# Rebuilding the first stage of a recurrence-and-MLP kernel: state copies on ScalarE, three score banks, later weight splitting, loads without zeros

## The diff under test

All of it acts in tile 0's recurrence and in the first MLP tile. (1) The first states, which have nothing to be added to, are copied out of PSUM by ScalarE instead of updated by VectorE. (2) Scores rotate over three PSUM banks (the third is an MLP bank that is still free), and TensorE issues the first part of a unit two units ahead instead of one. (3) VectorE's hats are split in two, at units 0 and 1 of the batch before. GpSimd takes the batches strictly as batch, end of batch, batch, end of batch. (4) Fewer weight blocks are split in the first stage (6 in place of 9 early ones, 2 in place of 4 on VectorE), the others within the first MLP tile. (5) The keys are loaded without the zeros that keep two heads apart; GpSimd writes these zeros on the chip, and each load is cut into 4 or 6 transfers by partition halves. All four batches of tile 0 are loaded before any weight. (6) The last part of unit (1, 0) and the first part of unit (1, 1) now stand before the first MLP step.

```diff
-W1_DVE = 4
-W1_EARLY = 9
+W1_DVE = 2
+W1_EARLY = 6
...
             if isinstance(j, int) and j == 0:
-                first = (a_ps, acc[0])[u % 2]
+                first = (a_ps, acc[0], h_ps[0])[u % 3]
...
+        def load_batch(sp, slot, source, j, b, landed):
+            def part(rows, start, stop, gap):
+                sp.dma_start(ring[rows, slot:slot + 1, start + gap:stop + gap],
+                             source[at(j), b, rows, start:stop].rearrange("o p c -> p o c")).then_inc(landed, 16)
+            upper, lower = slice(0, HPAD), slice(HPAD, P)
+            part(upper, 0, KEYS_END, 0)
+            part(lower, 0, HALF, 0)
+            part(upper, KEYS_END, SCOLS, GAP)
+            part(lower, HALF, SCOLS, GAP)
...
-            sp.dma_start(ring[:, 1, :], source[0, 1]).then_inc(ring_in[1], 16)
-            for f in range(2):
+            load_batch(sp, 1, source, 0, 1, ring_in[1])
+            for b in range(2, BATCH):
+                load_first(sp, source, b)
+            for f in range(W1STAGE):
                 load_w(weights1, w1_stage, w1_in, f)
...
+            pool.wait_ge(consts, 8)
+            for b in range(BATCH):
+                for i, blank in enumerate(blanks_of(b)):
+                    nc.gpsimd.memset(blank, 0.0).then_inc(apart, 1)
+                    pool.wait_ge(apart, 2 * b + i + 1)
...
             batch(0, 0)
             batch_end(0, 0)
-            batch(0, 1)
-            batch(0, 2)
-            for b, slices in enumerate((range(4, 6), range(6, 7), range(7, W1_EARLY)), 1):
+            for b in range(1, BATCH):
+                batch(0, b)
                 batch_end(0, b)
-                for f in slices:
-                    split_weights(w1_stage, w1_in, f)
-                if b < BATCH - 1:
-                    batch(*((0, 3), (1, 0))[b - 1])
+            batch(1, 0)
+            split_weights(w1_stage, w1_in, W1_DVE)
             batch_end(1, 0)
+            for f in range(W1_DVE + 1, 4):
+                split_weights(w1_stage, w1_in, f)
             batch(1, 1)
+            for f in range(4, W1_EARLY):
+                split_weights(w1_stage, w1_in, f)
             batch_end(1, 1)
...
-                    late = W1STAGE + W1_EARLY + f // 2 - 1
-                    if is_start(j) and f >= 2 and late < FT:
-                        split_weights(late)
+                    if is_start(j):
+                        for late in range(W1_EARLY + f, min(W1_EARLY + f + 2, FT)):
+                            split_weights(late)
...
-            for b, slices in enumerate((range(0, 5), range(5, 8), range(8, 11), range(11, 12))):
-                for f in slices:
-                    split_weights(f)
-                round_x(b)
-            for f in range(12, W1STAGE + W1_EARLY):
+            def first_state(u):
+                b, p = divmod(u, PAIRS)
+                act.wait_ge(masked, u + 1)
+                kv = banks(0, u)[1]
+                for i in range(2):
+                    rows, cols = slice(HPAD * i, HPAD * i + HD), slice(HD * i, HD * (i + 1))
+                    nc.scalar.activation(st_sb[rows, b, p, cols], kv[rows, cols], ACT.Copy).then_inc(state, 1)
+            act.wait_ge(consts, 8)
+            for u in range(UNITS):
+                b, p = divmod(u, PAIRS)
+                first_state(u)
+                if p == 2 and b > 0:
+                    round_x(b - 1)
+                if u >= UNITS - 4:
+                    split_weights(u - (UNITS - 4))
+            round_x(BATCH - 1)
+            for f in range(4, W1_EARLY):
                 split_weights(f)
...
             for u in range(UNITS):
                 b, p = divmod(u, PAIRS)
+                following = (0, b + 1) if b < BATCH - 1 else (1, 0)
+                if u == 0:
+                    dve.wait_ge(consts, 7)
                 mask_scores(0, u)
-                update_state(0, u)
-                if p == 0 and b > 0:
-                    take_y(0, b - 1)
-                prepare_batch(0, u)
-                if 0 <= u - 6 < W1_DVE:
-                    split_weights(w1_stage, w1_in, u - 6)
-                if p == 1 and b > 0:
+                if p == 0:
+                    if b > 0:
+                        take_y(0, b - 1)
+                    make_r_hats(*following)
+                if p == 1:
+                    make_k_hats(*following)
+                if p == 2 and b > 0:
+                    diag_sum(0, b)
+                if p == 3 and b > 0:
                     rest_x(0, b - 1)
+                if u >= UNITS - W1_DVE:
+                    split_weights(w1_stage, w1_in, u - (UNITS - W1_DVE))
             take_y(0, BATCH - 1)
+            diag_sum(1, 0)
             rest_x(0, BATCH - 1)
...
             unit_first(0, 0)
+            unit_first(0, 1)
             for u in range(UNITS):
-                if u < UNITS - 1:
-                    unit_first(0, u + 1)
+                if u < UNITS - 2:
+                    unit_first(0, u + 2)
                 unit_last(0, u)
                 b, p = divmod(u, PAIRS)
-                if p == 0 and b > 0:
+                if p == 1 and b > 0:
                     transposes(0, b - 1)
+            unit_first(1, 0)
             transposes(0, BATCH - 1)
-            unit_first(1, 0)
+            unit_last(1, 0)
+            unit_first(1, 1)
 
             pe.wait_ge(x_rest, BATCH)
+            pe.wait_ge(state, 2 * UNITS)
             pe.wait_ge(w_rest, 1)
             up_step(0, 0)
-            unit_last(1, 0)
-            unit_first(1, 1)
             unit_last(1, 1)
```

More of the change, by code:

```diff
@@ L32 @@
 LCOLS = VN0 + DM
+HALF = PAIRS * CHUNK
+KEYS_END = 2 * HALF
+GAP = HALF
+SCOLS = LCOLS - GAP
+LOADS = 4
 X2SLOTS = TILES - 1
@@ L123, in build, with blanks_of @@
         end, u_g = carve(end, HD)
-        fixed_g = ring[:, 0, 0:VN0]
+        fixed_g = hidden[:, :, :].rearrange("p a b -> p (a b)")[:, 0:VN0 - GAP]
+        def blanks_of(b):
+            return (loaded(0, b, KT0 + HALF, KN0)[0:HPAD, :], loaded(0, b, KT0, KT0 + HALF)[HPAD:P, :])
         looked = sem("looked")
@@ L145, in build @@
         consts = sem("consts")
+        apart = sem("apart")
         powers = sem("powers")
@@ L191, in keys_of @@
         def keys_of(j, b):
-            return loaded(j, b, KT0, KN0).rearrange("p (a i t) -> p a i t", a=PAIRS, i=2)
+            return loaded(j, b, KT0, KN0).rearrange("p (i a t) -> p i a t", a=PAIRS, i=2)
         def wait_loaded(eng, j, b):
             if isinstance(j, int) and j == 0:
-                eng.wait_ge(first_in[b - 2] if b >= 2 else ring_in[b], 32 if b >= 2 else 16)
+                eng.wait_ge(first_in[b - 2] if b >= 2 else ring_in[b], 16 * (LOADS + 2 if b >= 2 else LOADS))
             else:
-                eng.wait_ge(ring_in[b % 2], 32 * j + 16 * (b // 2))
+                eng.wait_ge(ring_in[b % 2], 16 * LOADS * (2 * j + b // 2))
         def x_tile(j, part):
@@ L277, in general_loads @@
                 for b in range(BATCH):
-                    sp.dma_start(stepped[at(j), b, :, 0:VN0].rearrange("o p c -> p o c"),
+                    sp.dma_start(stepped[at(j), b, :, 0:VN0 - GAP].rearrange("o p c -> p o c"),
                                  fixed_g.unsqueeze(1)).then_inc(g_stored, 16)
@@ L295, in general_loads @@
                             part = slice(q * rows + b * HEADS, q * rows + (b + 1) * HEADS)
-                            dst = stepped[at(j), b, i * PIECE:(i + 1) * PIECE, VN0:VN0 + DM]
+                            dst = stepped[at(j), b, i * PIECE:(i + 1) * PIECE, VN0 - GAP:SCOLS]
                             dst = dst.rearrange("o t (h d) -> h (o t) d", h=HEADS)
@@ L300, in general_loads, with load_first @@
             sp.wait_ge(g_stored, 16 * BATCH * (TILES + TILES * PIECES * QUARTERS))
-            sp.dma_start(ring[:, 0, :], stepped[0, 0]).then_inc(g_first, 16)
+            load_batch(sp, 0, stepped, 0, 0, g_first)
+        def load_batch(sp, slot, source, j, b, landed):
[7 more added lines that the diff above has]
+            part(lower, HALF, SCOLS, GAP)
+        def load_first(sp, source, b):
+            by_key, by_value = first_loads[b - 2]
+            landed = first_in[b - 2]
+            upper, lower = slice(0, HPAD), slice(HPAD, P)
+            split = RN0 - GAP
+            for rows, start, stop, gap in ((upper, 0, KEYS_END, 0), (lower, 0, HALF, 0),
+                                           (upper, KEYS_END, split, GAP), (lower, HALF, split, GAP)):
+                sp.dma_start(by_key[rows, start + gap:stop + gap], source[0, b, rows, start:stop]).then_inc(landed, 16)
+            for rows in (upper, lower):
+                sp.dma_start(by_value[rows, :], source[0, b, rows, split:SCOLS]).then_inc(landed, 16)
         def stream(sp, source):
@@ L310, in load @@
                 sp.wait_ge(dv, n)
-                dst = ring[:, b % 2:b % 2 + 1, :]
-                src = source[at(j), b, :, :].rearrange("o p c -> p o c")
-                sp.dma_start(dst, src).then_inc(ring_in[b % 2], 16)
```

(75 more changed lines are left out.)

3 lines of the change are left out of this document (removed).

## What the kernel has to compute

```python
for t in range(S):
    cur = einsum('bhd,bhe->bhde', u[None] * kt, vt)
    y[:, :, t] = einsum('bhd,bhde->bhe', rt, state + cur)
    state = w[None, :, :, None] * state + einsum('bhd,bhe->bhde', kt, vt)
x = y.transpose(0, 2, 1, 3).reshape(B * S, H * D)
h = x @ w_in; g = h * tanh(softplus(h)); x = g @ w_out      # first MLP
h = maximum(x @ w_in2, 0); out = h * h @ w_out2             # second MLP
```

## Baseline

| what | before |
|---|---|
| time, median of 3 runs (range) | 984.35 us (983.6 to 984.97) |
| the profiled execution: its time / its span | 984.53 us / 982.8 us |
| TensorE matmul busy | 948.3 us (96%) |
| VectorE / ScalarE / GpSimd busy | 575.6 / 494.8 / 177.5 us |
| HBM read | 47.38 MB |
| TensorE busy in 10-15, 15-20, 20-25, 25-30, 30-35 us | 3.82, 4.75, 5.00, 3.32, 4.62 us |
| TensorE busy in 35-40, 40-45, 45-50, 50-60, 60-70 us | 2.76, 2.56, 5.00, 4.73, 9.71 us |
| granted clock in 25-30, 30-35, 35-40, 40-45, 45-50, 50-60, 60-70 us | 0.98, 0.50, 0.84, 0.50, 0.50, 0.50, 0.80 |
| TensorE, VectorE, ScalarE busy in 80-100 us, clock | 19.07, 18.39, 11.81 us, 1.00 |

### Its profile

The page is one execution under the profiler, slowest core; times in us unless marked ns, Lnnn a source line. Parts: engine busy times, 40 slices in busy tenths (PEclk is TensorE's granted clock), DMA queues, the critical chain, the costliest instruction groups (busy, mean ns, idle before and its releaser), DMA issues.

```text
span 982.8 us, 13473 instructions
## 1 busy us (share of the span) xinstructions
PE 948.3 (96%) x4634; PEld 797.9 (81%) x4634; DVE 575.6 (59%) x966; ACT 494.8 (50%) x717; POOL 177.5 (18%) x136
## 2 busy tenths in 40 slices
PE   6779999999999999999999999999999999999998
PEld 5767888888888888888887788888888888888887
DVE  7848877777777777767745665434434334343332
ACT  1246666666566666666667883333333333333332
POOL 6444521122211112221100553000000000000000
PEclk9669999999999999999999999999999999999999
DMA  8422122211111111122030220000000000000000
GB/s 310 168 109 92 60 73 83 78 61 59 59 59 59 59 59 59 59 75 91 12 113 1 81 65 1 1 13 19 0 32 0 0 32 0 26 6 0 33 1 32
DMA packets 9822, 52.48 MB, mean 53 GB/s; under 512 B 1216, under 2 KB 1344, under 8 KB 6720
## 3 DMA queue, kind: packets, MB, share of 16 engines
q1 hardware_dynamic: 9792, 52.11, 14.6%
HBM read 47.38 MB, written 4.72 MB: 53 GB/s over the span
## 4 chain that ended last, share of the span: by engine, by line
PE 84%; DVE 6%; issue 3%; ACT 3%; DMA 3%; SPq 1%; DVEq 0%; ACTq 0%
PE acc L1034 25%; PE h L1021 13%; PE h L1023 12%; PE h L1022 12%; PE acc L1038 12%; PE a_ps L976 3%; DMA x_sb<-weights 2%; PE b_ps L1003 2%; PE y_ps L1003 1%; PE a_ps L981 1%; ACT L539 1%; DVE g_sb L792 1%; DVE hidden L808 1%; PE b_ps L998 1%; ACT hidden L521 1%
## 5 line engine op out<-in xcount | busy, mean ns | idle before, releaser
L1034 PE MATMUL acc<-g_sb,w_sb 128*128 128x512 f32 x1152 | 303.2, 398 | 3.5 <-DVE x_sb L856 3.5
L506 ACT ACTIVATE g_sb<-hidden 128x512 fp32r<-128x512 f32 x192 | 121.3, 632 | 280.8 <-PE acc L1038 253.1
L1034 PEld LDWEIGHTS acc<-g_sb,w_sb 128*128 128x128 f32 x1152 | 210.2, 189 | 46.7 <-DVE x_sb L856 4.3
L1021 PE MATMUL h<-x_sb,w_sb 128*128 (+1 forms) x576 | 233.3, 405 | 4.3 <-DVE x_sb L751 3.2
L1023 PE MATMUL h<-x_sb,w_sb 128*128 (+1 forms) x576 | 225.8, 392 | 0.0
L1022 PE MATMUL h<-x_sb,w_sb 128*128 (+1 forms) x576 | 225.4, 391 | 0.0
L792 DVE TENSOR_TENSOR g_sb<-hidden,g_sb 128x512 fp32r<-128x512 f32 x192 | 140.2, 730 | 117.2 <-ACT g_sb L506 116.7
L1038 PE MATMUL acc<-g_sb,w_sb 128*128 128x512 f32 x576 | 163.2, 391 | 0.0
L826 DVE SCALAR_TENSOR_TENSOR hidden<-h,hidden 128x512 f32<-128x512 f32 x96 | 66.4, 692 | 117.9 <-ACT hidden L558 117.6
L1021 PEld LDWEIGHTS h<-x_sb,w_sb 128*128 128x128 f32 x576 | 109.2, 190 | 26.1 <-issue 3.6
L1023 PEld LDWEIGHTS h<-x_sb,w_sb 128*128 128x128 f32 x576 | 108.6, 189 | 23.6
(11 more groups left out here) (116 smaller groups left out, 828.3 us busy)
## 6 DMA issues: line engine op xcount, KB each, us to landing
ring<-loads SPq DMA_DIRECT2D x22, 1408.0 KB, 5.9
x_sb<-weights SPq DMA_DIRECT2D x16, 384.0 KB, 5.2
ring<-weights SPq DMA_DIRECT2D x16, 384.0 KB, 3.1
out<-x_sb SPq DMA_DIRECT2D x5, 768.0 KB, 3.3
hidden<-loads SPq DMA_DIRECT2D x1, 1024.0 KB, 9.4
x_sb<-loads SPq DMA_DIRECT2D x1, 1024.0 KB, 11.8
x_sb<-loads SPq DMA_DIRECT2D x2, 384.0 KB, 11.2
out<-ring SPq DMA_DIRECT2D x3, 256.0 KB, 2.1
```

The costliest lines, as they stand in the source:

```text
L506: nc.scalar.activation(g_sb[:, par, 0, :], q_sb[:, par, :], ACT.Copy).then_inc(g_round, 1)
L1021: nc.tensor.matmul(h_ps[i][:, :], wt[0], xs[0], start=k == 0, stop=False)
L1034: nc.tensor.matmul(acc[c][:, :], w_sb[:, part, f, DM + c * P:DM + (c + 1) * P], g_sb[:, i, 0, :], start=f == 0 and part == 0, stop=False)
```

## Forecast, written ahead of the run

The prediction took a first-stage loop over VectorE and GpSimd, nearly 9 us a batch, as the bound. First MLP product 12 us earlier, first MLP tile 1 us dearer: 984.35 - 12 + 1 = 973 us, range 966 to 980 us.

## Timing with the edit

The edit hardly moved the run time (-0.3%).

The changed kernel takes 981.45 us (median of 6 runs, 979.68 to 983.1) against 984.08 us: ratio 0.997, 95% interval 0.9959 to 0.9981. It is faster by 2.6 us, where 11 us were forecast.

The account below looks back on a forecast made before the run.

Parts of the forecast that it names:

- the first MLP product at 11.2 + 4 x 8.8 + 3 = 49.5 us: End of the first stage: the first MLP product was to come 12 us earlier than 61.2 us.
- 11.2: Start of the first stage: 11.2 us, from the 11.18 us at which the stage started in the kernel before.
- 4 x 8.8: First stage: four batches, each nearly 9 us by a loop from VectorE's diagonal sum over GpSimd to the next batch.
- + 3: End of the first stage: 3 us for the last copies before the first MLP product.
- The cost in the first MLP tile: 1 us: First MLP tile: later weight splitting costs perhaps 1 us, as VectorE is already near full there.
- the forecast way to a slower kernel: First MLP tile: moved splits, GpSimd and VectorE slowing each other, late weights; 1 us per 16 steps, 988 us; slower: chance 0.03.
- TensorE's pace of 2.2 us a unit: First stage: units follow each other at 2.2 us where nothing stops them, about 35 us for 16 units.
- the waits for weight work: First stage: ScalarE's copies of x queue behind weight blocks, 3.54 us before one; VectorE fits weight rests between masks.

## Looking back

### Why the prediction was wrong

The time forecast was 973 us, between 966 and 980; it is 981.45. The direction was right, the size four times too large.

**The main cause.** Moving the weight blocks out of the first stage is what makes the kernel faster: done alone in the kernel before, with the loads of all batches put ahead of the weights, it gave 977.74 us against 984.65, and removed the stops of 4.68 and 4.20 us that TensorE had for a VectorE that was taking the rest of a weight block or waiting for a copy of x behind one. Two other parts of the same change give most of that back. The loads cut into four transfers cost about 4.3 us (with the loads of before the changed kernel took 977.11 instead of 981.45 us), and GpSimd's strict order cost about 3.3 us (with its keys one batch ahead it took 978.17). With both put right it took 971.05 us. The small gain is the difference of a large gain (some 13 us) and two losses (10.4 us together).

**The step that failed: the first MLP product at 11.2 + 4 x 8.8 + 3 = 49.5 us.** This sum took TensorE's first scores at 11.2 us, four batches of 8.8 us each by a loop of waits over VectorE and GpSimd, and 3 us of last copies. The product came at 59.56 us, and each of the three terms was too small.
- *4 x 8.8.* A batch took 10.29 us. The prediction saw the loop from the diagonal sum over GpSimd to the next batch, and made it nearly 9 us of VectorE and GpSimd. But the loop also runs through TensorE: VectorE takes the y of the batch before ahead of the hats, this waits for that batch's last unit, and with two units of look-ahead that unit's last part stands behind the first part that waits for GpSimd's keys. That is 3.6 us of TensorE, left out. The other members were set too high: 3.5 us of VectorE and 3.2 us of GpSimd were measured. With GpSimd one batch ahead and the loads of before, a batch took 8.96 us: 8.8 was right for TensorE's own work, but that is the time without the loop. From the first scores to the end of the last unit's last part (51.22 + 1.78 = 53.00 us) the four batches took 40.7 us, 5.5 more than 35.2: 4.6 us of it are stops, 1.95 + 0.67 for the late batch 1 and 0.98 twice for GpSimd.
- *11.2.* The first scores came at 12.32 us. The prediction gave the new loads no cost. They take SyncE 2.5 us in place of 0.4 per batch, and SyncE began batch 1's 2.2 us later. Batch 0 landed so late that GpSimd's first product began at 9.68 us (7.55 with the loads of before) and ran beside VectorE's key hats, which took 2.02 instead of 1.22 us. Batch 1 landed 3.94 us later than with the loads of before (18.57 against 14.63 us), so that VectorE waited 3.33 us and TensorE had the stops of 1.95 + 0.67 us; its landing stands in the chain that sets the first MLP product, which came 3.95 us later.
- *+ 3.* From the end of the last unit to the first MLP product it was 59.56 - 53.00 = 6.6 us: the first part of unit (1, 0), the last transposes, a stop of 1.13 us, unit (1, 0)'s last part and unit (1, 1)'s first part. The last two were read in the diff and not added; some 3 us of them only moved, since before they stood after the first MLP step. That is why 59.56 against 61.23 understates the gain, and the second step's 64.47 against 67.10 gives it.

Together 5.5 + 1.1 + 3.6 = 10.2 us, which is 59.56 - 49.5 within rounding.

**The cost in the first MLP tile: 1 us.** It was 2.0 us in the two traces. The changed kernel began the second MLP step 2.63 us ahead and the last step of that tile 0.63 us ahead. The pieces differ in kind. From 74 to 78 us TensorE had a granted clock of 0.57 where the kernel before had 1.00, which took 1.6 us. Stops of 0.23 and 0.53 us behind VectorE late in the tile, which the kernel before lacks, came with another 1.3 us. Some 1.2 us were won where only the kernel before stopped, for 0.93 us. That splitting ten weight blocks within the tile, in place of seven, and rounding ten there in place of two, is the cause isn't shown: the kernel before with the weights moved alone, which splits as late, lost 0.9 us there. Waits by the microsecond for late weights, the forecast way to a slower kernel, did not occur. That the executions differ by 2.52 us in the end is luck of the clock: from 520 to 540 us, where the change does nothing, the kernel before ran at 0.91 and 0.92 and the changed one at 1.00, and 1.85 us came back. Of the six other kernels' traces four fall below 1.00 at that stop (0.83 to 0.92) and two do not.

**What was right.** TensorE's pace of 2.2 us a unit was the right price at half clock, and the waits for weight work were real and went. The waiting was the right thing to look at; the change made new waiting.

**The clock.** The stage ran at a granted clock of 0.50 (1.2 GHz) from 20 to 60 us though TensorE was busy for 90% of it. At this clock TensorE's own work on a batch is 8.96 us, and it did not bind the changed kernel by itself. Idle bf16 products of 512 columns between its units raised the clock to 1.00 in half of the stage, and the time stayed (982.34 us), as TensorE then stood up to 2.55 us at a time for GpSimd. With GpSimd ahead, one profiled run had units at 1.11 us from 31 us on and took 973.02 us, while the other four runs of the same kernel took 977.9 to 979.0. That those four ran the whole stage at half clock fits but isn't shown, as there is one trace of each kernel. The Trainium skill, "TensorE: Matmul & The Clock Gate", section "What's actually happening", says that the point at which the clock rises varies from run to run of one kernel; the spread of 967.0 to 974.0 us of the kernel with both parts put right would fit that, but only its slowest run has a trace, and no run here shows it.

**Left open.** States on ScalarE, the third score bank, the two units of look-ahead, VectorE's hats in two parts and the moved unit were never tried one by one. Together they are worth the difference between the kernel with both losses removed and the one with the weights moved alone, 977.74 - 971.05 = 6.7 us (intervals of the ratios 0.984 to 0.9882 and 0.9914 to 0.9961, apart). How the 4.3 us of the loads divide was read from the traces and not separated by a run: about 1.9 us are issue time and 2.2 us the longer gap in SyncE behind its branch, whose cause is open. GpSimd's writing of the zeros ended at 8.30 us, ahead of batch 0's landing, and held nothing up.

### What to carry to other kernels

Follow a loop of waits until it closes, through every engine, in the new instruction order: looking further ahead on one engine can put a wait of that engine in front of the very work that another engine needs to release it. Saving bytes by cutting one transfer into four has to be priced at the issuing queue, above all where the first transfers of a kernel are waited for. Follow the lead of a changed kernel through the whole trace: an end that agrees with the stage can be a loss and a lucky clock that cancel. When a change bundles several parts, price each part that adds work as carefully as those that remove waits; here two unpriced ones took back 10.4 of the 13.0 us that the others gave (984.08 - 971.05).

### What the runs showed of the hardware that was not expected

- A transfer of half the partitions costs SyncE no less issue time than one of all: four took 2.46 to 2.51 us, some 0.6 us each, one whole transfer 0.33 to 0.42. Reading 13% fewer bytes (41.09 against 47.38 MB) took a larger share of the DMA engines' time, 17.2 against 14.6% of the span.
- Behind a branch SyncE issued nothing for 2.94 and 3.10 us with whole loads and 4.50 to 5.28 us with cut ones, and no wait is shown there.
- TensorE ran without one stop for 38.5 us (10.59 to 49.07) and stayed at half pace all through: units of small fp32 products at 2.11 us each.
- The granted clock that the windows print is not reliable in the first stage. For that run they give 1.00 from 10 to 50 us while the durations are those of half clock:

```profile
30.00:40.00 10.00, 10.00 (x50) 10.00 (x49) 4.87 (x10) 2.85 (x10) 4.01 (x4) 1.00 0.40 144
```

In the same way the kernel before printed 1.00 from 10 to 20 us where its units took 2.2 us. The durations decide. The Trainium skill, "TensorE: Matmul & The Clock Gate", section "Seeing it yourself", warns that clock events in traces have been seen to be unreliable; this trace agrees, with 1.00 printed over units of 2.11 us.
